# Grams placed directly ahead of the cross and inverse products on TensorE

### What is the reference?

```python
k_n = k / (np.linalg.norm(k, axis=-1, keepdims=True) + 1e-06)
for t in range(S):                       # S = 768, state (4, 8, 48, 48)
    y[:, :, t] = np.einsum('bhd,bhde->bhe', q[:, :, t], state)
    v_old = np.einsum('bhde,bhd->bhe', state, kt)
    state = state + bt[:, :, :, None] * np.einsum('bhd,bhe->bhde', kt, vt - v_old)
x = y as (3072, 384)
h = (x @ w1) * (x @ w2) @ w3;  x = h @ w_out          # 384 -> 1024 -> 1024 -> 384
h = x @ w_in;  solu = h * softmax(h);  out = layernorm(solu) * g_ln @ w_out2
```

### Which lines change?

In a chunk with key grams, the first of the two runs stood between the two sides of one `up`, and the second between the `up` of slot 2 and the first side of that of slot 3. Both are moved behind one more side: the first now stands directly ahead of the cross product, the second directly ahead of the inverse's lower half. In the second chunk the query grams, which stood between two sides, are moved directly ahead of the cross product in the same way. No work is added or left out, and the programs of the other engines are the same.

```diff
@@ -1737,17 +1737,16 @@
                     if tt == 0:
                         pe.wait_ge(inverse, n + 1)
                     apply_inverse(n, par, tt, 0, rhs, u1_done)
-                    fill(tt, 1, 0)
+                    fill(tt, 1)
                     if early:
                         next_key_grams(n, 0)
                     elif ahead and tt == 1:
                         next_query_grams(n, 0 if n == 0 else 1)
-                    fill(tt, 1, 1)
                     cross_half(n, par, tt)
                     fill(tt, 2)
+                    fill(tt, 3, 0)
                     if early:
                         next_key_grams(n, 1)
-                    fill(tt, 3, 0)
                     apply_inverse(n, par, tt, 1, rhs2, u2_done)
                     fill(tt, 3, 1)
                     fill(tt, 4)
```

### What did one profiled run look like?

The page is one execution under the profiler, slowest core; times in us unless marked ns, Lnnn a source line. Parts: engine busy times, 40 slices in busy tenths (PEclk is TensorE's granted clock), DMA queues, the critical chain, the costliest instruction groups (busy, mean ns, idle before and its releaser), DMA issues.

```text
span 694.1 us, 22162 instructions
## 1 busy us (share of the span) xinstructions
PE 678.7 (98%) x9476; PEld 606.3 (87%) x9476; DVE 440.0 (63%) x659; ACT 392.1 (56%) x650; POOL 213.0 (31%) x224
## 2 busy tenths in 40 slices
PE   6999999999999999999999999999899999999997
PEld 4657899999999999999999888888689999999997
DVE  5969747775793793884112444433587777777772
ACT  4673356357348446543445444443587777777772
POOL 2694312341452351343223100000144333333320
PEclk9999999999999999999999999999999999999999
DMA  8981322432341432341015856600334544444421
GB/s 291 388 266 51 125 85 78 151 106 80 108 131 57 120 117 61 116 154 48 34 48 190 259 179 179 195 8 1 60 73 84 85 94 91 94 89 89 84 54 47
DMA packets 87192, 79.28 MB, mean 114 GB/s; under 512 B 50048, under 2 KB 73728, under 8 KB 87104
## 3 DMA queue, kind: packets, MB, share of 16 engines
q1 hardware_dynamic: 84432, 74.73, 39.0%
q10 hardware_dynamic: 2672, 3.24, 1.3%
HBM read 47.55 MB, written 18.87 MB: 96 GB/s over the span
## 4 chain that ended last, share of the span: by engine, by line
PE 94%; DMA 2%; issue 1%; DVE 1%; ACT 1%; SPq 0%; DVEq 0%; ACTq 0%
PE ps L1694 32%; PE ps L614 14%; PE ps L654 14%; PE ps L629 13%; PE ps L1708 5%; PE ps L1648 3%; PE ps L1619 3%; PE ps L1570 2%; DMA kt<-in_w3t 2%; PE ps L1601 2%; PE ps L1561 2%; PE ps L1661 2%; PE ps L1631 1%; PE ps L1675 1%; ACT e L392 0%
## 5 line engine op out<-in xcount | busy, mean ns | idle before, releaser
L1091 POOL TENSOR_TENSOR msb<-asb 128x256 f32<-128x256 f32 x88 | 76.0, 866 | 202.6 <-ACT asb L1469 197.8
L1469 ACT COPY asb<-ps 128x512 f32<-128x512 f32 x96 | 55.9, 586 | 114.0 <-PE ps L1694 113.5
L336 POOL COPY mrest<-mfirst 128x1024 uint16<-128x1024 uint16 x22 | 42.7, 1943 | 206.4 <-DVE mfirst L527 206.4
L392 ACT ACTIVATE e<-ps,stats 128x1024 f32<-128x1024 f32 x24 | 26.8, 1116 | 52.3 <-DVE stats L513 48.5
L614 PE MATMUL ps<-mh,w34h 128*128 128x512 f32 x144 | 56.0, 389 | 0.0
L614 PE MATMUL ps<-ml,w34h 128*128 128x512 f32 x144 | 56.0, 389 | 0.0
L614 PE MATMUL ps<-mh,w34l 128*128 128x512 f32 x144 | 56.0, 389 | 0.0
L1694 PE MATMUL ps<-xh,w1h 128*128 128x256 f32 x288 | 55.8, 302 | 0.0
L1694 PE MATMUL ps<-xh,w2h 128*128 128x256 f32 x288 | 52.2, 290 | 0.0
L1694 PE MATMUL ps<-xl,w2h 128*128 128x256 f32 x288 | 50.1, 283 | 0.0
L1694 PE MATMUL ps<-xh,w2l 128*128 128x256 f32 x288 | 50.0, 282 | 0.0
(11 more groups left out here) (184 smaller groups left out, 1663.5 us busy)
## 6 DMA issues: line engine op xcount, KB each, us to landing
m_dram<-msb SPq DMA_DIRECT2D x42, 256.0 KB, 2.4
mrest<-m_dram SPq DMA_DIRECT2D x36, 256.0 KB, 5.8
kt<-in_keys SPq DMA_DIRECT2D x12, 512.0 KB, 4.5
vs<-in_vtok SPq DMA_DIRECT2D x12, 384.0 KB, 3.7
ks<-in_ktok SPq DMA_DIRECT2D x12, 384.0 KB, 4.5
out<-wst SPq DMA_DIRECT2D x48, 96.0 KB, 2.2
z<-in_queries SPq DMA_DIRECT2D x12, 256.0 KB, 4.2
mfirst<-m_dram SPq DMA_DIRECT2D x12, 256.0 KB, 5.5
```

The lines of the kernel that those rows point to most:

```text
L336: pool.tensor_copy(planes[:, s, 0, :], ubuf16[:, s, :, 0]).then_inc(l_split, 1)
L392: act.activation(e[:, :], hb[s], ACT.Exp, bias=nmax[:, s:s + 1], accum_out=es[:, s:s + 1]).then_inc(expd, 1)
L1091: pool.tensor_tensor(stage(half, f)[:, f % 2, :], asb[:, f % 2, 0:HT], asb[:, f % 2, HT:2 * HT], ALU.mult).then_inc(product, 1)
L1469: act.copy(asb[:, f % 2, :], abbank[f % 2]).then_inc(a_kept, 1)
```

### What were the times without the change?

| | |
|---|---|
| time, median of 3 (lowest, highest) | 698.61 us (697.51, 699.99) |
| the profiled execution's own time | 695.86 us |
| its span | 694.1 us |
| TensorE (PE) busy | 678.7 us, 98% |
| VectorE (DVE) busy | 440.0 us, 63% |
| ScalarE (ACT) busy | 392.1 us, 56% |
| GpSimd (POOL) busy | 213.0 us, 31% |
| chain that ended last | PE 94%, of it L1694 (`up`) 32% |

### Did it help?

New time over old: 1.016, so slower.

| | before | after |
|---|---|---|
| median (lowest, highest) | 698.76 us (697.51, 699.99), 4 runs | 710.14 us (706.83, 713.16), 4 runs |
| ratio to before | | 1.016, 95% interval 1.010 to 1.022 |
| the profiled execution's own time | 695.86 us | 706.83 us |
| its span | 694.1 us | 705.0 us |

A forecast was written before the change was run, and what follows sets the result against it. TensorE was taken to set the end. From 698.6 us, 2.0 to 2.5 us saved on interruptions of up and 4.5 to 4.9 us added by waits for us gave about 701.1 us, range 698.2 to 703.0.

The forecast's parts named there:

- The direction: Whole kernel: slower by over 0.3% was given chance 0.50, within 0.3% 0.41, faster by over 0.3% 0.09.
- What sets the end: Whole kernel: TensorE sets the end, busy for 98% of the span and hardly waiting where the change acts.
- What is saved: Interruptions of up, three in each of groups 1 to 4, one in group 0: 13 x 0.19 = 2.5 us or rather less.
- The step that failed: Moves other than the second key grams: they keep their slack, first key grams' copies ending before the second's are due.
- The predicted wait: Before the outputs, after the second key grams: TensorE waits about 1.13 us for us, 4.5 to 4.9 us in four groups.

### Why was the prediction wrong?

It forecast 701.1 us, 698.2 to 703.0, 0.35% slower. The kernel took 710.1 us, 11.4 us or 1.6% more than before. The direction and the way of reading were right, and the place of the wait was not.

- **What sets the end.** TensorE was said to set it. That is right: it is busy for 98% of the span before, and the waits put into it came back in the time.
- **What is saved.** 13 interruptions of the block's matmuls were said to be worth 0.19 us each, 2.0 to 2.5 us. Where no wait stood in the way that is what was measured: with the query grams moved, a group's second chunk of 64 tokens fell from 26.50 to 26.31 us. In the first chunks, the two new waits cut the joined stretch of the block's matmuls again, and each cost about 0.25 us more than its own length.
- **The step that failed.** "The other moves keep their slack: the first key grams' copies end before the second's are due", it said. The gram copies were looked at, but not what stands behind them in ScalarE's order: the copies that free the banks of the first dense block's own matmuls. **The main cause of the 11 us is there.** ScalarE stood idle waiting for grams that now come later, with finished results of the block behind them in its program. After the first grams it needs 2.34 us for the diagonals, 1.49 for the corners and 0.58 for the block's copy. TensorE is back at that bank after 0.81 us of cross product and 2.35 us of one unit, and waits 1.42 us (the difference of 1.25 and the delays of the signals). After the second grams it is 2.34 + 0.58 against 0.81 + 1.27, and TensorE waits 0.99 us. In four groups that is 9.1 us in eight waits, where the kernel before had none, and 11.7 us with what each wait cost beyond its own length. By its letter the sentence held in the changed kernel, where the first grams' copies end at 279.67 us and the second grams start at 281.60. But with the first key grams alone moved it did not: TensorE waited 0.86 us in each of four chunks for those very copies before the second grams.
- **How it was shown.** With the whole change kept and only those two copies put ahead of the gram copies in ScalarE's program, all eight waits were gone and the time was 701.1 us (699.6 us for the kernel before in the same set of runs). With no matmul moved and one such copy put later, four waits of 3.08 us appeared, and the kernel took 716.2 us beside 696.7.
- **The predicted wait.** The outputs were said to wait 1.13 to 1.2 us for the copy of the inverse's result, behind diagonals, transpose and root. In the changed kernel they do not: TensorE, held up by 1.24 us before that, gets there 5.33 + 1.24 = 6.57 us after the grams, and the copy ends 6.46 us after them. Once the waits for the block's copies were taken away, it appeared as summed, 1.22 us in three chunks of four, and the time of that kernel was the one predicted, 701.1 us (the interval of its ratio, 1.000 to 1.007, leaves room for some 2.5 us either way). The term was right, but it was hidden behind a nearer wait on the same queue.
- **The sum.** Between the first and the last unit of the block the kernel grew by 9.6 us. The two waits of a chunk cost 1.69 and 1.24 us: from the first key grams to the second TensorE took 7.02 us, and from the second to the query grams 6.57, where the same TensorE program took 5.33 and 5.33 with the block's copies put ahead of the grams' and the root behind the copy of the inverse's result. In four groups that is 11.7 us. Less 13 interruptions of 0.19, 2.5 us, it is 9.2. The other 0.4 us is a balance of gaps that the profile marks as issue, within runs of small matmuls: one of 1.54 us in the first group is gone, group 4's second chunk has one of 1.14 where 0.17 us was lost before, and others are 0.78 and 0.73 us where they were 0.55 and 0.18. What makes them is open; no run was aimed at them. The remaining 1.3 us of the profiled pair lie before the first unit, where profiles of one kernel differ by more.
- **The clock.** It is not the main cause: the ten runs of the changed kernel show 0.990 to 0.999, the first four of them between 0.990 (712.8 us) and 0.999 (707.4 us), and those of the kernel before 0.990 to 1.000. But it can explain part of the spread from 704 to 713 us: a clock lower by 0.009 is, by an estimate, 0.009 x 705 = 6 us.

The Trainium skill, PSUM — Partial Sum Buffer, Engine vs sequencer instructions, says that the queues of ScalarE, VectorE and GpSimdE are strictly first in, first out. The trace agrees: ScalarE idled 2.55 us before the second diagonals while a block's result behind them in its program was ready.

### What carries over to other kernels?

Before a producer is moved later, read the consumer engine's program, not only the consumer: everything behind the copy that now starts later starts later too, and whatever frees a buffer of the engine that sets the end is the first to look at. The saving of 0.19 us per place was real, about 2 us in all, and the copies that slipped cost 9.1 us of waits, 11.7 us with what the waits cut. If a producer is moved, move its consumer's place in the other engine's order with it (the block's copies put ahead: ratio 1.004 in place of 1.016), or don't move the producer later: a placement with no key grams later than before had none of these waits and took as long as the kernel before (ratio 1.001). And a wait that is added to the engine that sets the end costs more than the profile marks: compare the starts of the same work in two traces.

### What did the runs show of the hardware?

- A wait of 3.08 us on TensorE was followed by 5.7 us at a granted clock of 0.50 (1.2 GHz), in which three matmuls of 256 columns took 0.84 us instead of 0.52, so that a chunk lost up to 2.2 us beyond the wait. In two profiles of the changed kernel the granted clock was 1.00 behind waits of 1.42 and 0.99 us. The Trainium skill, TensorE: Matmul & The Clock Gate, What's actually happening, says that the lower clock is the default and activity releases it; what followed the 3.08 us wait agrees: 0.50 from 108.0 to 113.7 us of steady work, and 0.99 from there to 120.
- Shorter idle times can be followed by the lower clock too. Behind issue gaps of 1.84 and 1.96 us at the same place of two kernels the granted clock was 0.58 and 0.59 for a stretch of 3 us, while behind gaps of 1.54 and 1.56 us at other places it was 1.00.
- A wait on a semaphore can appear as "issue": with the first key grams alone moved, the second ones stood 0.86 us, until 0.1 us after ScalarE's last copy of the corners, for which their program waits, and the profile named no releaser.
- Single runs of the kernel before spread from 694.3 to 703.6 us (68 runs in three sets, with medians of 699.6, 698.5 and 696.7), with granted clocks between 0.990 and 1.000. The medians' intervals are about 0.3% either way, so a change of 2 us is seen in the chunk lengths of one profile and hardly in the medians.
